# The third group of attention scores placed right behind the second, the turned bonus in another bank

**Profile.** One profiled execution on the slowest core, in us unless ns is written; L12 is line 12 of the kernel. 1 busy time (PEld: TensorE's weight loads), 2 busy tenths in 40 slices (PEclk: granted clock), 3 DMA queues, 4 the chain that ended last, 5 costly groups with the idle time before them and its releaser, 6 DMA issues.

```text
span 402.4 us, 15018 instructions
## 1 busy us (share of the span) xinstructions
PE 371.2 (92%) x5994; PEld 283.7 (71%) x5994; DVE 286.7 (71%) x564; ACT 216.9 (54%) x675; POOL 123.5 (31%) x175
## 2 busy tenths in 40 slices
PE   8999999999999999998999999999999998699590
PEld 8987777777777788665778777777777775464250
DVE  8899999999999744785666677767777774430172
ACT  1487677776777764234555565565556562201051
POOL 3234443345433450124212322222222225440000
PEclk9999999999999999999999999999999999699986
DMA  8967665676658994013093699595777972389829
GB/s 311 412 221 246 256 222 194 211 243 236 251 191 269 427 407 172 3 22 109 20 362 148 255 340 374 187 350 193 301 253 257 332 265 77 117 296 375 327 111 361
DMA packets 31237, 97.60 MB, mean 243 GB/s; under 512 B 3998, under 2 KB 14346, under 8 KB 29658
## 3 DMA queue, kind: packets, MB, share of 16 engines
q1 hardware_dynamic: 29402, 93.81, 63.1%
q0 software_dynamic: 1792, 3.17, 2.5%
HBM read 85.53 MB, written 11.45 MB: 241 GB/s over the span
## 4 chain that ended last, share of the span: by engine, by line
PE 52%; DVE 7%; DMA 4%; issue 2%; SPq 1%; DVEq 0%; ACT 0%
PE a_bank L749 18%; PE y_bank L758 17%; DMA weights_of<-combs 4%; PE a_bank L613 2%; PE y_bank L900 2%; DVE x_all L1506 1%; PE a_bank L681 1%; PE y_bank L508 1%; PE a_bank L809 1%; PE y_bank L572 1%; PE sums_bank L508 1%; DVE k_in L1204 1%; PE y_bank L567 1%; PE sums_bank L621 1%; PE ktok_bank L621 1%
## 5 line engine op out<-in xcount | busy, mean ns | idle before, releaser
L749 PE MATMUL a_bank<-w_sb,work 128*32 128x256 f32 x1248 | 79.3, 382 | 1.5 <-ACT work L1072 1.5
L758 PE MATMUL y_bank<-w_sb,work 128*32 128x192 f32 x1664 | 80.0, 326 | 0.6 <-ACT work L1099 0.5
L1542 POOL TENSOR_SCALAR_AFFINE_SELECT a_sb<-a_sb 128x512 f32<-128x512 f32 x48 | 53.6, 1119 | 85.7 <-ACT a_sb L988 85.7
L758 PEld LDWEIGHTS y_bank<-w_sb,work 128*32 128x32 f32 x1664 | 66.3, 110 | 8.7 <-DVE work L1357 1.2
L749 PEld LDWEIGHTS a_bank<-w_sb,work 128*32 128x32 f32 x1248 | 43.3, 109 | 26.9 <-issue 14.5
L1072 ACT ACTIVATE work<-work 32x96 f32<-32x96 f32 x108 | 30.4, 282 | 40.7 <-PE a_bank L749 38.4
L998 ACT ACTIVATE bonus_v<-v_sb,bonus 128x48 f32<-128x48 f32 x192 | 44.9, 327 | 0.0
L1401 DVE TENSOR_TENSOR ys<-work 32x192 f32<-32x192 f32 x104 | 36.9, 355 | 9.9 <-ACT work L1099 9.2
L1357 DVE STREAM_TRANSPOSE work<-hid 128x256 f32<-128x256 f32 x53 | 23.6, 446 | 26.3 <-PE y_bank L758 23.0
L546 PE MATMUL a_bank<-r_in,k_in 64*128 64x128 f32 x384 | 34.3, 297 | 1.2
L546 PEld LDWEIGHTS a_bank<-r_in,k_in 64*128 64x128 f32 x384 | 25.1, 186 | 10.7 <-issue 5.9
(11 more groups left out here) (309 smaller groups left out, 603.5 us busy)
## 6 DMA issues: line engine op xcount, KB each, us to landing
w_sb<-in_moe_w SPq DMA_DIRECT2D x20, 1536.0 KB, 10.6
e_sb<-in_moe_w SPq DMA_DIRECT2D x9, 1536.0 KB, 12.5
wrk_sb<-in_wrk SPq DMA_DIRECT2D x16, 768.0 KB, 7.1
wrk_sb<-in_wrk SPq DMA_DIRECT2D x15, 780.0 KB
v_sb<-in_vt SPq DMA_DIRECT2D x16, 288.0 KB, 2.8
tokens<-x_all SPq DMA_DIRECT2D x4, 1152.0 KB, 21.0
x_all<-in_moe_w SPq DMA_DIRECT2D x3, 1536.0 KB
out<-x_all SPq DMA_DIRECT2D x12, 384.0 KB, 3.9
```

The source lines that it names most:

```text
L749: last = nc.tensor.matmul(out[SUB * g:SUB * (g + 1), 0:FB], x[:, kk, :], w1_sb[j][:, kk, FB * g:FB * (g + 1)], start=(kk == 0), stop=(kk = ...
L758: last = nc.tensor.matmul(bank[4][SUB * g:SUB * (g + 1), 0:YW], h_t[:, SUB * k:SUB * (k + 1)], w2_sb[j][:, k, d:d + YW], start=(b == 0), s ...
L1542: nc.gpsimd.affine_select(out=x, in_=x, compare_op=ALU.is_gt, fill=0.0, base=0, pattern=[[0, 2], [0, 2], [1, C]], channel_multiplier=-1).t ...
```

**Old kernel.**

| | before |
|---|---|
| median of 3 runs, us | 405.24 (404.37 to 405.53) |
| profiled execution, time / span, us | 404.39 / 402.4 |
| TensorE matmul (PE) busy | 371.2 us, 92% |
| VectorE (DVE) busy | 286.7 us, 71% |
| ScalarE (ACT) busy | 216.9 us, 54% |
| GpSimd (POOL) busy | 123.5 us, 31% |
| attention | about 0 to 153 us of the span |

**Reference program.**

```python
def _attn_ref(r, k, v, w, u):
    B, H, S, D = r.shape                     # 4, 8, 768, 48
    state = np.zeros((B, H, D, D))
    for t in range(S):
        kt, vt, rt, wt = (k[:, :, t], v[:, :, t], r[:, :, t], w[:, :, t])
        cur = np.einsum('bhd,bhe->bhde', u[None] * kt, vt)
        y[:, :, t] = np.einsum('bhd,bhde->bhe', rt, state + cur)
        state = wt[:, :, :, None] * state + np.einsum('bhd,bhe->bhde', kt, vt)
    return y

def reference(...):
    x = _attn_ref(...)      # then rows of 384 per token
    x = _moe_ref(x, ...)
    return _moe2_ref(x, ...)
```

**Patch.** TensorE makes the third group of scores directly behind the second, and the turned bonus before the chunk sums. The turned bonus is written into `ktok_bank`, once ScalarE has copied the turned k out of it, in place of the free columns of the third scores' bank. ScalarE copies the third scores before the bonus. Before the next pair's k is turned into `ktok_bank`, TensorE waits for the copy of the bonus.

```diff
@@ k_transposes(n)
                 if n:
                     pe.wait_ge(ktok_copied, 2 * n)
+                    pe.wait_ge(bonus_copied, 2 * n)
                     pe.wait_ge(state_ready, n)
@@ bonus_turned(n)
-                out = bonus_cols(3 * n + 2)
                 pe.wait_ge(bonus_copied, 2 * n + 1)
                 for b in range(2):
-                    last = nc.tensor.transpose(out[:, b * C:(b + 1) * C], bonus_ch[:, b * C:(b + 1) * C], ident[:, :])
+                    last = nc.tensor.transpose(ktok_bank[:, b * C:(b + 1) * C], bonus_ch[:, b * C:(b + 1) * C], ident[:, :])
@@ TensorE, for n in range(PAIRS)
                 if n == 1:
                     pe.wait_ge(ktok_copied, 2)
+                    pe.wait_ge(bonus_copied, 2)
                     idle_products(14, ktok_bank[:, 0:P])
...
                 a_products(n, 0)
                 bonus_rows(n)
                 a_products(n, 1)
+                a_products(n, 2)
                 if n >= 2:
                     y_transposes(n - 2)
+                pe.wait_ge(ktok_copied, 2 * n + 1)
+                bonus_turned(n)
                 chunk_sums(n)
-                bonus_turned(n)
-                a_products(n, 2)
                 if n:
                     y_products(n - 1)
@@ ScalarE, copy_bonus(n)
                 act.wait_ge(bonus_full, 2 * n + 2)
-                act.wait_ge(a_full, 3 * n + 3)
-                nc.scalar.activation(bonus[:, :, :], bonus_cols(3 * n + 2).rearrange("p (i s) -> p i s", s=32)[:, :, 0:2],
+                nc.scalar.activation(bonus[:, :, :], ktok_bank[:, 0:2 * C].rearrange("p (i s) -> p i s", s=32)[:, :, 0:2],
                                      ACT.Copy).then_inc(bonus_copied, 1)
@@ ScalarE, for n in range(PAIRS)
                 copy_a(n, 1)
+                copy_a(n, 2)
                 copy_bonus(n)
-                copy_a(n, 2)
                 weigh_v(n)
```

**After the run.** New time over old: 0.9891, so faster.

The kernel after takes 400.18 us (median of 10 runs, 399.68 to 400.39), the kernel before 404.22 us in the same comparison (403.44 to 405.92). The ratio is 0.9891, with a 95% interval from 0.9874 to 0.9907. The profiled execution took 399.14 us, its span is 397.2 us, against 404.39 and 402.4.

The account below looks back on a forecast made before the run. The prediction took VectorE to bound attention at an unchanged 8.36 us a pair, with TensorE bounding its end. Only 0.45 us there was gained: 405.24 - 0.45 = 404.8, stated as 404.9 us, range 403.4 to 407.0.

Parts of the forecast that it names:

- VectorE sets the pace, and ScalarE's wait for the third scores is off the path: Attention stage: VectorE bounds each pair; the change ends ScalarE's wait, 18.3 us in eleven pairs, without shortening the path.
- Nothing hangs on that wait but the weighing of v and GpSimd's last mask: Attention, ScalarE's wait ahead of the bonus copy: only these two operations depend on it, so ending it gains nothing there.
- VectorE keeps its 8.36 us a pair: Attention, each pair of heads: the time from one line 1182 scan to the next stays 8.36 us after the change.
- The chunk sums stay 0.14 us ahead of their reader: Attention, each pair: the sums, moved later, end at 66.83, before the scan of line 1211 starts at 66.97.
- the feared stall: Strongest way to slower: sums end some 0.3 us later, stalling VectorE's scan 0.15 us in each of 15 pairs: 407.5 us.
- 0.45 us at the end of attention: TensorE sets the pace there; its 0.28 us wait for the copy of y and one 0.17 us pause go.
- The sum: Whole kernel: 405.24 less 0.45 us gives 404.8 us, stated as 404.9 us.

**Why the prediction was wrong.**

The forecast was 404.9 us from 405.24, a third of a microsecond of gain, with a range from 403.4; measured were 400.18 us from 404.22, 4.0 us.

The main cause of the gain: GpSimd's mask of the third scores ran against two products of VectorE whose inputs both lie in SBUF. It waited for the first and then stalled the second, the product that makes the weighted k, which took 1.39 us instead of 0.94. VectorE sets attention's pace, so each pair of heads paid that. With the third scores made earlier the mask is over before these products begin, and a pair takes 8.10 us instead of 8.42. Moving only that mask in the kernel before, with TensorE's and ScalarE's order untouched, gave 0.9894 of the time, against 0.9891 for the whole change.

- **VectorE sets the pace, and ScalarE's wait for the third scores is off the path.** Right as far as it goes. In the kernel where only the mask moved, ScalarE waited 1.66 us as before and the time fell all the same. In the kernel after, ScalarE's 1.67 us are gone, and it waits 1.05 us for VectorE instead, before it weighs v.
- **Nothing hangs on that wait but the weighing of v and GpSimd's last mask.** True of the semaphores, and the step that failed began here: the mask was set aside because nobody waited for its result. Its start was not free of consequence, since it decided which VectorE operation the mask met.
- **VectorE keeps its 8.36 us a pair.** This is the step that failed. It took the durations of VectorE's operations as fixed and looked only at whether a release came late. The timeline had the sign of the opposite: two products of one form and shape, 768 columns each, at 1.39 and 0.95 us, and masks of one shape at 0.64 and 1.32 us. A stall inside an instruction is counted as busy; the engine showed no idle time and was still waiting. From these rows the forecast would have been 0.45 us times some 14 pairs, 6.3 us, less what the masks cost elsewhere. Measured: 0.32 us a pair, and 4.3 us from the third pair's decay scan to the last pair's. One thing that the masks cost elsewhere is known: the first mask stretches a five-column product to 0.44 us on average, where it was 0.31.
- **The chunk sums stay 0.14 us ahead of their reader.** Right in sign: they ended at 65.59 and the scan that reads them started at 65.95, so 0.36 us was left, and the feared stall didn't come in the steady pairs. It came once, at the start: in its second turn VectorE waited 2.06 us for the sums of the first pair (from 15.79 to 17.85) where it had waited 1.01 (to 16.80). Of these 1.05 us, 0.57 came back in the same turn, as its products no longer met a mask; the next decay scan started 0.5 us later than before (21.28 against 20.80).
- **0.45 us at the end of attention.** Right in kind, too large in size. From the last pair's first scores to the last output products the time fell from 11.72 us (138.19 to 149.91) to 11.43 us (134.38 to 145.81), 0.29 us, and TensorE's wait of 0.28 us for the copy of y is gone. It has nothing to do with the masks: without any the same stretch fell from 11.73 to 11.43 us. That ScalarE's order brings it, as the prediction had it, is not borne out: with that order put back it took 11.42 us.
- **The sum.** In the profiled executions attention loses 0.5 us up to the third pair's decay scan, wins 4.3 us from there to the last pair's, and 0.3 us behind it: 4.1 us. The time fell by 4.0 us in the medians. The forecast held only the last share. The slowdown that it warned of, a stall in each pair and 407.5 us in all (outside its own range), did not come.

The Trainium skill has the rule, on the page SBUF — State Buffer, section "Who interferes with whom": a VectorE instruction with two SBUF inputs contends with a GpSimd instruction that reads SBUF. The Trainium skill adds, on the same page in the section "Summary: rules for kernel authors", that the second one to issue blocks fully until the first is through. The traces agree: a mask of 0.64 us, which reads and writes SBUF, took 1.32 us when it was issued at the start of such a product, it added 0.45 us to the next one, and it added nothing to two operations that read PSUM with one input (0.73 and 0.74 us with masks beside them, 0.73 and 0.75 us in the kernels without masks).

Without any masks both orders took 7.86 us a pair and 396.5 and 397.2 us in all. That excludes a gain per pair from TensorE's and ScalarE's order by itself. With the new order kept and only the third mask held back until it met the products, the weighted k took 1.39 us again and attention lost 3.1 of its 4.1 us. TensorE's busy time did not decide it: it was 364.2 us in that kernel, which kept a quarter of the gain, and 371.8 us in the one in which only the mask moved, which had all of it. The kernel with the mask held back took 0.9949 of the time of before, a little better than attention explains; the rest of that is open.

**What to carry to other kernels.**

When an engine looks saturated, compare the durations of its equal instructions before taking them as fixed: a spread like 0.95 against 1.39 us is a wait that no idle column shows. Lay the timelines of VectorE and GpSimd side by side, and put GpSimd's work beside VectorE operations that read PSUM, or behind a long scan that such operations follow, rather than between products with two SBUF inputs. A reorder on a third engine can be worth its effect on when GpSimd starts.

**What the runs showed of the hardware.**

- A mask issued during a scan or product of VectorE with two SBUF inputs seems to wait until shortly before its end: a mask takes 0.64 us alone, 1.32 us when issued 0.1 us into a product of 0.93 us, and two masks take 1.96 us when issued 0.84 us into a scan of 1.77 us. The next VectorE operation of that kind then waits for the mask: 0.45 us on a product of 0.94.
- Small operations are not spared. The five-column product took 0.10 us without masks and 0.46 us where it met one. In the kernel in which only the third mask moved, the scan of 1.77 us grew to between 2.12 and 2.23 us in the three pairs in which a mask had just begun as it was issued.
- VectorE's busy time in the whole kernel fell by 5.1 us and GpSimd's by 13.7 us with the same instructions, so a busy share alone doesn't say how much work there is.
